# q and k rows padded from 40 to 48, one weight unit changed places with its neighbour, and an earlier release of the copies at a layer change

**Trace summary.** The page is one execution under the profiler, slowest core; times in us unless marked ns, Lnnn a source line. Parts: engine busy times, 40 slices in busy tenths (PEclk is TensorE's granted clock), DMA queues, the critical chain, the costliest instruction groups (busy, mean ns, idle before and its releaser), DMA issues.

```text
span 412.5 us, 10076 instructions
## 1 busy us (share of the span) xinstructions
PE 406.8 (99%) x3883; PEld 385.9 (94%) x3883; DVE 259.5 (63%) x534; ACT 278.0 (67%) x481; POOL 163.0 (40%) x130
## 2 busy tenths in 40 slices
PE   8998999999999999999999999999999999999997
PEld 5798999999999999999999999999989988998896
DVE  6687877695687759536366667866564465455460
ACT  5987557246426624622475798979779778887991
POOL 4478605223330422332078046550452254155243
PEclk9999999999999999999999999999999999999999
DMA  6994710440170049000422400000000000010001
GB/s 210 291 306 134 166 50 3 114 154 0 52 188 25 1 112 289 15 3 2 143 75 66 119 10 2 2 32 2 0 33 1 2 0 0 2 64 2 1 2 64
DMA packets 15827, 28.21 MB, mean 68 GB/s; under 512 B 2544, under 2 KB 8432, under 8 KB 15792
## 3 DMA queue, kind: packets, MB, share of 16 engines
q1 hardware_dynamic: 15404, 26.74, 21.9%
q10 hardware_dynamic: 388, 0.99, 0.7%
HBM read 25.73 MB, written 2.00 MB: 67 GB/s over the span
## 4 chain that ended last, share of the span: by engine, by line
PE 86%; ACT 6%; issue 3%; DVE 2%; POOL 1%; DMA 1%; ACTq 0%; DVEq 0%; POOLq 0%
PE bank L1240 41%; PE bank L1248 27%; PE bank L1493 10%; PE bank L1168 2%; PE bank L1183 2%; PE bank L1199 1%; ACT decay L546 1%; POOL act_lo L507 1%; PE bank L1209 1%; DMA qs<-q_t 1%; PE bank L1215 1%; PE bank L1469 1%; ACT soft L710 1%; ACT act_hi L725 0%; DVE top L807 0%
## 5 line engine op out<-in xcount | busy, mean ns | idle before, releaser
L507 POOL TENSOR_TENSOR act_lo<-hid,act_hi 128x512 fp32r<-128x512 f32 x48 | 66.0, 1407 | 96.4 <-ACT act_hi L725 96.4
L1240 PE MATMUL bank<-x_lo,wi_hi 128*128 128x256 f32 x330 | 88.6, 283 | 0.0
L1248 PE MATMUL bank<-wo_hi,act_hi 128*128 128x320 f32 x256 | 79.6, 311 | 1.0 <-DVE act_lo L231 1.0
L1248 PE MATMUL bank<-wo_hi,act_lo 128*128 128x320 f32 x256 | 79.1, 309 | 0.0
L1248 PE MATMUL bank<-wo_lo,act_hi 128*128 128x320 f32 x256 | 79.1, 309 | 0.0
L231 POOL TENSOR_TENSOR act_lo<-act,act_hi 128x512 fp32r<-128x512 f32 x28 | 36.2, 1293 | 102.7 <-ACT act_hi L573 102.7
L1240 PE MATMUL bank<-x_hi,wi_hi 128*128 128x256 f32 x220 | 64.5, 293 | 0.0
L1240 PEld LDWEIGHTS bank<-x_lo,wi_hi 128*128 128x128 f32 x330 | 63.1, 191 | 0.0
L1240 PE MATMUL bank<-x_hi,wi_lo 128*128 128x256 f32 x220 | 62.2, 283 | 0.0
L918 DVE TENSOR_TENSOR act<-bank,act 128x512 f32<-128x512 f32 x48 | 33.1, 690 | 44.0 <-ACT act L567 43.4
L567 ACT ACTIVATE act<-bank 128x512 f32<-128x512 f32 x48 | 28.7, 597 | 41.4 <-PE bank L1240 39.1
(11 more groups left out here) (154 smaller groups left out, 934.1 us busy)
## 6 DMA issues: line engine op xcount, KB each, us to landing
stage<-w_out SPq DMA_DIRECT2D x8, 640.0 KB, 4.6
decay<-neg_top_rows SPq DMA_DIRECT2D x8, 512.0 KB, 3.7
stage<-w_in SPq DMA_DIRECT2D x6, 512.0 KB, 6.9
ks<-k_t SPq DMA_DIRECT2D x12, 160.0 KB
kt<-k_tok SPq DMA_DIRECT2D x6, 320.0 KB, 6.9
out<-out_sb SPq DMA_DIRECT2D x12, 160.0 KB, 1.9
v<-v_tok SPq DMA_DIRECT2D x5, 328.0 KB, 6.3
qs<-q_t SPq DMA_DIRECT2D x10, 160.0 KB
```

The source lines that it names most:

```text
L507: pool.tensor_tensor(act2_lo[:, half, p, :], hid[:, p, :], act2_hi[:, half, p, :], ALU.subtract).then_inc(low2, 1)
L1240: last = pe.matmul(dst, w, x, start=(n == 0), stop=(n == len(parts) - 1))
L1248: last = pe.matmul(dst[b][:, 0:DM], a[:, t], w[:, j, :], start=(first and n == 0), stop=(last_tile and n == 2))
```

**Old kernel.**

| | before |
|---|---|
| median of three runs | 415.99 us (414.3 to 416.36) |
| the profiled execution | 414.31 us |
| its span | 412.5 us |
| TensorE busy | 406.8 us, 99% |
| ScalarE busy | 278.0 us, 67% |
| VectorE busy | 259.5 us, 63% |
| GpSimd busy | 163.0 us, 40% |
| TensorE in the chain that ended last | 86% |

**Reference program.**

```
m_new = max(f + m, i);  fs = exp(f + m - m_new);  is = exp(i - m_new)
C = fs*C + is * v k^T;  n = fs*n + is * k
y = sigmoid(o) * (C q) / max(|n.q|, 1)
layer 1:  g = h - tanh(h),           h = x @ w_in1;  x = g @ w_out1
layer 2:  g = h * tanh(softplus(h)), h = x @ w_in2;  out = g @ w_out2
```

**Modification.** The q and k arrays by feature get 8 rows of zeros behind each head's 40, the loads take 48 rows, and the tiles `qs` and `ks` hold them; the matmuls still read 40 rows of a head (104 of the tile). The units of layer 1 are in the order in, in, out, in, out, in, out, out. Unit 1 (now inward) is split by GpSimd and unit 2 (now outward) by VectorE. Chunk 1's q and k are loaded ahead of unit 2 and no longer behind it. At the change to layer 2 VectorE's copies into `hid` wait until all high parts of layer 1 are made, and no longer for its last out products.

```diff
@@ -13,7 +13,8 @@
 
 
 def build(nc, q_t, k_t, k_tok, v_tok, o_tok, gate_i, gate_f, w_in1, w_out1, w_in2, w_out2, out):
-    CH, _, D, HP, L = q_t.shape
+    CH, _, DR, HP, L = q_t.shape
+    D = k_tok.shape[3]
     NH = 2 * HP
     DM, DF = w_in1.shape
     NB = 2
@@ -22,6 +23,7 @@
     E = D + 1
     ODD = 64
     R = ODD + D
+    RR = ODD + DR
     QH = 4
     NQ = NH // QH
     G = CH
@@ -40,7 +42,8 @@
     LAG = 2
     H_BANKS = 2
     SLOTS = 5
-    POOL_UNITS = (0, 2, 3, 4, 5, 6, 7, 8, 9, 10, 11, 14, 15)
+    POOL_UNITS = (0, 1, 3, 4, 5, 6, 7, 8, 9, 10, 11, 14, 15)
+    IN_UNITS, OUT_UNITS = (0, 1, 3, 5), (2, 4, 6, 7)
     assert L == P and REM == 64 and HB * E <= 512 and QH * L == 512 and 2 * GT == 512
 
 
@@ -86,8 +89,8 @@
     wo1_lo = place("wo1_lo", [P, FT, DM], F32R)
     mix_at = at[0]
     decay = place("decay", [P, NH, L], F32)
-    qs = place("qs", [R, HP, L], F32)
-    ks = place("ks", [R, HP, L], F32)
+    qs = place("qs", [RR, HP, L], F32)
+    ks = place("ks", [RR, HP, L], F32)
     flat = nc.dram_tensor("neg_top_rows", (NH, L), F32).ap()
     v1 = place("v1", [P, NH, E], F32)
     kt = place("kt", [P, NH, D], F32)
@@ -231,6 +234,12 @@
         eng.tensor_tensor(act_lo[:, p % RING, :], act[:, p % RING, :], act_hi[:, p % RING, :],
                           ALU.subtract).then_inc(last_low if p == NP - 1 else lows, 1)
 
+    def part_of(n):
+
+        if n < 8:
+            return n in IN_UNITS, (IN_UNITS if n in IN_UNITS else OUT_UNITS).index(n)
+        return n % 8 < WU, n % WU
+
     def weight_unit(n):
 
         slot = slot_of(n)
@@ -238,7 +247,7 @@
         w_in, w_out = (w_in1, w_out1) if second == 0 else (w_in2, w_out2)
         whi, wlo = (wi1_hi, wi1_lo) if second == 0 else (wi2_hi, wi2_lo)
         vhi, vlo = (wo1_hi, wo1_lo) if second == 0 else (wo2_hi, wo2_lo)
-        inward, u = (n % 2 == 0, n // 2) if second == 0 else (n < WU, n % WU)
+        inward, u = part_of(n + 8 * second)
         if inward:
             c = slice(u * 512, (u + 1) * 512)
             raw = wi2_raw[:, :, c] if slot is None else stage[:, slot, :].rearrange("p (t n) -> p t n", t=3)
@@ -294,7 +303,7 @@
         if whole:
             eng.wait_ge(w_high, n + 1)
         _, raw, hi, lo = weight_unit(n)
-        inward = n % 8 % 2 == 0 if n < 8 else n % 8 < WU
+        inward = part_of(n)[0]
         for half in halves:
             part = (slice(None), slice(None), slice(256 * half, 256 * half + 256)) if inward else \
                 (slice(None), slice(2 * half, 2 * half + 2))
@@ -319,7 +328,7 @@
                 sp.wait_ge(sums, 2 * c)
             for dst, src in ((ks, k_t), (qs, q_t)):
                 for odd in range(2):
-                    sp.dma_start(dst[odd * ODD:odd * ODD + D, :, :],
+                    sp.dma_start(dst[odd * ODD:odd * ODD + DR, :, :],
                                  src[bass.ds(c, 1), odd].rearrange("a d h t -> (a d) h t")).then_inc(qk_in, 16)
 
         def load_values(c):
@@ -371,15 +380,15 @@
         for dst, src in ((gi, gate_i), (gf, gate_f)):
             sp.dma_start(dst[:, 0:2, :], src[0:2].rearrange("a h t -> h a t")).then_inc(gates0_in, 16)
         for odd in range(2):
-            sp.dma_start(ks[odd * ODD:odd * ODD + D, :, :],
+            sp.dma_start(ks[odd * ODD:odd * ODD + DR, :, :],
                          k_t[bass.ds(0, 1), odd].rearrange("a d h t -> (a d) h t")).then_inc(qk_in, 16)
         sp.wait_ge(scanned, 1)
         load_keys(0)
         load_weights(sp, 0)
         load_weights(sp, 1)
         gate_loads(2, 0)
+        loads_qk(1, True)
         load_weights(sp, 2)
-        loads_qk(1, True)
         load_weights(sp, 3)
         loads_tok(1)
         for n in range(4, 6):
@@ -478,7 +487,7 @@
         pool.wait_ge(first_high, 1)
         split_low(pool, 0, (0,), False)
         split_low(pool, 0, (1,))
-        split_low(pool, 2)
+        split_low(pool, 1)
         weigh_keys(1, False)
         split_low(pool, 3)
         split_low(pool, 4)
@@ -654,7 +663,7 @@
         act_.activation(spark[:, :], filler[:, 0:1], ACT.Exp).then_inc(act_link, 1)
         act_.wait_ge(qs_clear, 1)
         for odd in range(2):
-            act_.dma_start(qs[odd * ODD:odd * ODD + D, :, :],
+            act_.dma_start(qs[odd * ODD:odd * ODD + DR, :, :],
                            q_t[bass.ds(0, 1), odd].rearrange("a d h t -> (a d) h t")).then_inc(qk_in, 16)
         act_.sem_inc(kept, 1)
         gate_exponentials(0)
@@ -966,7 +975,7 @@
         for b in range(NB):
             update_state(0, b, True)
         gate_columns(1, False, 1)
-        split_low(dve, 1)
+        split_low(dve, 2)
         before_loop = links[0]
 
         def first_group():
@@ -1089,7 +1098,7 @@
         split_low(dve, 13)
         gather(1)
         clips(0, True)
-        dve.wait_ge(outs, RING + NP * G)
+        dve.wait_ge(highs, NP * G)
         for p in range(PU):
             copy_out(p)
         products(0)
@@ -1180,7 +1189,7 @@
             pe.wait_ge(state_ready, 2 * c - 1 + b)
             for n in range(BP):
                 for t in TOKEN_HALVES if first else TOKEN_QUARTERS:
-                    pe.matmul(inter[t, 2 * n * E:2 * (n + 1) * E], qs[:, BP * b + n, t], state[:, BP * b + n, :],
+                    pe.matmul(inter[t, 2 * n * E:2 * (n + 1) * E], qs[0:R, BP * b + n, t], state[:, BP * b + n, :],
                               start=True, stop=True)
 
         def sum_chunk(c, b, part, first, halves=True):
@@ -1277,7 +1286,7 @@
                 if p == 0:
                     pe.wait_ge(x_ready, 2 * g + 2)
                 if first:
-                    wait_split(pe, p - p % 2, p % 2)
+                    wait_split(pe, IN_UNITS[p // 2], p % 2)
                 pe.wait_ge(residues, NP * g + p + 1)
                 if first and p == 1:
                     pe.wait_ge(weights, NQ + 1)
@@ -1292,7 +1301,7 @@
                     if first:
                         pe.wait_ge(weights, 2 * NQ)
                 if first:
-                    wait_split(pe, p - p % 2 + 1, p % 2)
+                    wait_split(pe, OUT_UNITS[p // 2], p % 2)
                 wait_low(pe, g, p)
             j = 2 * p + half
             last = project_out(act_hi[:, p % RING, :], act_lo[:, p % RING, :], j, wo1_hi, wo1_lo, j == 0,
@@ -1551,7 +1560,8 @@
     CH = S // L
 
     def by_feature(a):
-        return np.ascontiguousarray(a.reshape(B * H // 2, 2, CH, L, D).transpose(2, 1, 4, 0, 3))
+        rows = a.reshape(B * H // 2, 2, CH, L, D).transpose(2, 1, 4, 0, 3)
+        return np.ascontiguousarray(np.pad(rows, ((0, 0), (0, 0), (0, 8), (0, 0), (0, 0))))
 
     def by_step(a):
         return np.ascontiguousarray(a.reshape(B * H, CH, L, D).transpose(1, 2, 0, 3))
```

**Outcome.** The edit hardly moved the run time (+0.46%).

| | before | after |
|---|---|---|
| median | 414.74 us (414.19 to 416.36, 8 runs) | 417.09 us (416.74 to 417.22, 8 runs) |
| the profiled execution | 414.31 us | 417.06 us |
| its span | 412.5 us | 415.3 us |
| TensorE busy | 406.8 us | 407.8 us |

The ratio is 1.0046 (95% interval 1.0032 to 1.0061): slower by half a per cent, about 2 us.

The account below looks back on a forecast made before the run. TensorE is fed by a ScalarE and VectorE chain in layer 1's first group and is back to back afterwards. The chain's 1 to 3 us delay, with about 0.8 won back, was forecast as 416.0 + 1.5 = 417.5 us, range 414.3 to 420.0.

Parts of the forecast that it names:

- the first residue move by 1 to 3 us: First group of layer 1: the chain of residue, high part and low part comes 1 to 3 us later.
- the two halves of VectorE's split lose up to 2 us: First group of layer 1: VectorE's split of unit 2, beside GpSimd's, may lose up to 2 us more.
- about 0.8 us back: First group of layer 1: about 0.8 us won back where the low part no longer meets GpSimd.
- the padding at best shorten waits: q and k loads: padding can at best shorten their waits, 0.4 us in two pieces.
- the earlier copies at the layer change: Chain around the layer change: all time is TensorE's, so letting the copies go earlier is worth about 0.
- The strongest rival: Chunk 1's q and k come earlier; the 1.0 us stall and 0.4 us of load waits vanish: 414.6 us; faster 0.1.

**Why the prediction was right, and where its terms were off.**

The main cause: the change gave VectorE the low split of the weight unit whose high part ScalarE makes second, and GpSimd that of the unit made first. VectorE's split then starts later and runs into GpSimd's (3.77 us instead of 1.56). The first residue of layer 1 (VectorE's h - tanh(h) for the first feature tile) stands behind it and starts at 26.87 us, where it had started at 22.36. TensorE waits 2.0 us for it and stops for another 0.5 us before the first out tile. With only these two low splits given back to their old engines, everything else of the change kept, the kernel took 413.7 us beside 417.0 us for the whole change (medians of the executions under 419 us; 413.73 and 417.75 us over all), and TensorE had no wait in group 0 at all. About 0.8 us of these 3.3 us may not be the splits': in the two traces the first scores already start that far apart, ahead of them.

- The forecast was 417.5 us, a rise of 1.5 over a base of 416.0; measured were 417.09 us, with the kernel before at 414.74 in the same set. The mechanism and the direction hold. That the total is within 0.4 us is partly luck: the base, a median of three executions, was 1.3 us too high, and the rise of 2.35 us was forecast 0.85 too small. The waits in group 0 changed by 2.0 + 0.5 - 1.0 = 1.5 us, just the forecast rise; the rest of the difference of the two traces lies in the start, which the forecast did not have. The prediction gave "the same" a chance of 0.5 and "slower" 0.4 without saying where one ends; the ratio of 1.0046 is small, and clear of noise.
- The prediction had the first residue move by 1 to 3 us. It moved by 26.87 - 22.36 = 4.5 us, of which 1.3 us is the later start of the first scores. The 3.2 us that are left are just above the range.
- It had the two halves of VectorE's split lose up to 2 us beside GpSimd's. They lost 3.77 - 1.56 = 2.2 us. With GpSimd held back until VectorE's split was done, the split took 1.56 us and the first out tile came 1.5 us closer, so the collision is shown and not only argued.
- It won about 0.8 us back in the first low part of the activations, which no longer meets GpSimd. That low part took 0.68 us after and 1.53 before, so 0.85. The wait of TensorE that went, 1.0 us, is for a later low part, though. In the kernel before, that one stands behind small VectorE steps of the recurrence that were held up beside GpSimd's next split:

```profile
28.41 1.70 DVE L807 TENSOR_TENSOR_SCAN top<-rows,m_old 16x128 f32<-16x128 f32 x1
30.15 1.34 DVE L809 TENSOR_TENSOR m_new<-cum,top 16x1 f32<-16x1 f32 x1
```

  Away from it the same two steps took 0.47 and 0.15 us. With the two splits on their old engines the first low part still took 1.46 us, and the 1.0 us wait was gone all the same. So the size of this term came out by luck; its path was another.
- It had the padding at best shorten waits for the q and k loads. In the trace after, the first q load landed later (5.07 us after its issue instead of 3.54) and the first scores started 1.3 us late. In single traces that start lies at 6.54 and 6.81 us with 40 rows and at 7.03, 7.09 and 7.86 us with 48; with GpSimd held back, q landed as late as in the whole change, at 7.84 us. But the padding alone measured 414.22 us beside 414.99 (ratio 0.9945 to 1.0016), no difference. Whether the late start is a part of the 2 us of the whole change stays open.
- It put the earlier copies at the layer change at about 0, read from a stretch, 285 to 320 us, that does not hold the layer change: that lies at 240 us, where TensorE waited 0.2 us for a copy. That wait is gone after. The term is small; the window was wrong.
- The strongest rival had chunk 1's q and k come so much earlier that the 1.0 us wait vanishes, giving 414.6 us. They came no earlier: their loads wait for the scores of chunk 0, and q was issued at 12.60 us where it had been issued at 11.23. The wait did vanish, and with the splits on their old engines the median of the executions under 419 us was 413.70 us beside 414.44 for the kernel before. A gain of about 0.7 us is likely (eight of nine executions lie at 414.10 us or below, twelve of thirteen of the kernel before at 414.30 or above), but the ratio over all executions, 0.9984 (0.9935 to 1.0033), does not settle it.
- Not foreseen: unit 2's load now queues behind the wait of the q and k loads. In the trace of the whole change without the padding it landed at 24 us, 2.8 us after ScalarE was ready for it, and the kernel took 416.53 us (ratio 1.0036); in that trace the two splits did not meet. In the traces with the padding ScalarE did not wait for it. That the padding is the reason is not shown.

**What to carry to other kernels.**

When work changes places between VectorE and GpSimd, look at which of the two runs beside the other afterwards: here two splits from SBUF to SBUF mostly added up (3.77 us for what takes 1.56 alone), so a split ahead of a chain should be early and alone. Give the engine of the chain the unit that is ready first, and the engine with slack the one that is ready later. Before moving a load forward, look at what it waits for: whatever stands behind it in the queue waits too. A change made of several parts can hide a gain behind a loss: exchange one pair back before judging the whole.

**What the runs showed of the hardware.**

- VectorE operations that read two SBUF tiles waited for whole GpSimd instructions in these traces. An operation on 16x1 elements (L818) shows it best in VectorE's timeline of the kernel after: it took 1.82 us beside GpSimd's split that started at 32.70, against 0.15 us for the same operation at 4.18.

```profile
32.73 1.82 DVE L818 TENSOR_TENSOR m_new<-cum,top 16x1 f32<-16x1 f32 x1
```

The Trainium skill, SBUF — State Buffer, section "SBUF: two separate sides", says that of a VectorE operation with two SBUF inputs and a GpSimd operation that reads SBUF, the one that starts first holds their shared pair of ports for its whole instruction while the other is blocked; the turns of 1.40, 2.41 and 2.45 us in group 0 agree.

- The 48-row loads kept more of the DMA engines busy, and the rate did not follow. Busy times from 4.40 to 4.90 us, when q is being loaded, of the kernel before and then after: the DMA share goes from 0.59 to 1.15, the rate from 229 to 205 GB/s. In the same stretch the other trace with 40 rows has 0.67 at 229 GB/s, and the six traces with 48 rows have 0.97 to 1.23 at anything from 197 to 320 GB/s (320 with the padding alone).

```profile
4.40:4.90 0.50, 0.50 (x3) 0.02 (x1) 0.47 (x3) 0.38 (x1) 0.01 (x1) 1.00 0.59 229
```

```profile
4.40:4.90 0.50, 0.50 (x3) 0.01 (x1) 0.47 (x3) 0.39 (x1) 0.00 (x0) 1.00 1.15 205
```

The Trainium skill, DMA: Bandwidth & Descriptors, section "Why a DMA increments its semaphore by 16 and not by 1", says that a transfer is spread over the largest number of engines up to 16 that divides the slowest dimension of both its sides, which is 10 for 40 rows and 16 for 48; the shares of 0.59 and 0.67 are near 10/16 and agree.

- A wait of TensorE can cost more than its length. After the 1.9 us wait of the kernel without padding the granted clock was 0.61 from 28.0 to 32.4 us, a mix of its two levels (1.2 and 2.4 GHz), and weight loads of 128x128 from 29.1 to 32.1 us took 0.33 us instead of 0.19. The 28 matmuls behind the wait took 2.71 + 2.90 = 5.6 us, against 2.14 + 1.99 = 4.1 us in the trace of the whole change, where the clock stayed at 1.00 after the 2.0 us wait. With the padding alone, after the 3.0 us wait, it was 0.52 from 36.5 to 40.0 us. How much of this reaches the end of the kernel is open. Busy times of the kernel without padding:

```profile
28.00:32.40 4.40, 4.40 (x23) 4.16 (x23) 2.87 (x8) 4.40 (x12) 1.33 (x2) 0.61 0.96 280
```
